# Linear attention and two expert layers on one core: v and state in 64-column slots, gate weights padded to 128 columns, depth-major loads issued two chunks ahead

**Profile.** The page is one execution under the profiler, slowest core; times in us unless marked ns, Lnnn a source line. Parts: engine busy times, 40 slices in busy tenths (PEclk is TensorE's granted clock), DMA queues, the critical chain, the costliest instruction groups (busy, mean ns, idle before and its releaser), DMA issues.

```text
span 889.6 us, 12678 instructions
## 1 busy us (share of the span) xinstructions
PE 816.9 (92%) x4462; PEld 755.0 (85%) x4462; DVE 540.5 (61%) x589; ACT 424.4 (48%) x586; POOL 148.1 (17%) x155
## 2 busy tenths in 40 slices
PE   4989999999972699999757999999999999999997
PEld 3989999999972699999746898899889889988986
DVE  6655444445428466767516677667766775776676
ACT  2322223222220454564416866567567656755771
POOL 4644434434411122121200000000000000000000
PEclk8855555555555799999979999999999999999999
DMA  5654445444203476666520000010010010000100
GB/s 184 207 172 154 131 155 158 137 157 146 91 18 120 145 246 205 222 216 217 185 71 1 9 28 32 4 36 0 35 35 0 35 35 0 35 0 1 36 1 35
DMA packets 36826, 82.26 MB, mean 92 GB/s; under 512 B 4042, under 2 KB 22620, under 8 KB 36802
## 3 DMA queue, kind: packets, MB, share of 16 engines
q1 hardware_dynamic: 30096, 70.79, 24.5%
q0 software_dynamic: 2304, 6.23, 2.0%
q10 hardware_dynamic: 4402, 4.93, 1.6%
HBM read 70.21 MB, written 12.58 MB: 93 GB/s over the span
## 4 chain that ended last, share of the span: by engine, by line
PE 43%; DVE 4%; ACT 2%; issue 1%; ACTq 0%; DVEq 0%
PE ps_h L1336 7%; PE ps_h L1337 7%; PE ps_h L1338 7%; PE ps_res L1352 7%; PE ps_res L1353 7%; PE ps_res L1354 7%; PE ps_h L1327 1%; ACT h L1410 1%; DVE n L1464 1%; DVE n L1462 1%; DVE g_lo L1468 1%; ACT e L1414 0%; DVE g_hi L1466 0%; DVE e L1475 0%; DVE n L1479 0%
## 5 line engine op out<-in xcount | busy, mean ns | idle before, releaser
L1352 PE MATMUL ps_res<-both_hi,g_hi 128*128 128x384 f32 x352 | 120.9, 344 | 4.2 <-DVE g_lo L1454 4.2
L1353 PE MATMUL ps_res<-both_lo,g_hi 128*128 128x384 f32 x352 | 120.3, 342 | 0.0
L1354 PE MATMUL ps_res<-both_hi,g_lo 128*128 128x384 f32 x352 | 120.2, 342 | 0.0
L1410 ACT ACTIVATE h<-ps_h 128x512 f32<-128x512 f32 x96 | 56.6, 598 | 129.3 <-PE ps_h L1338 107.9
L443 ACT ACTIVATE v_bonus<-rows_in,bonus 128x48 f32<-128x48 f32 x192 | 45.9, 321 | 151.3 <-DVE x_out L361 124.4
L1336 PE MATMUL ps_h<-x_hi,both_hi 128*128 128x512 f32 x288 | 114.3, 397 | 1.9 <-DVE x_lo L1440 1.4
L1337 PE MATMUL ps_h<-x_lo,both_hi 128*128 128x512 f32 x288 | 114.2, 397 | 0.0
L1338 PE MATMUL ps_h<-x_hi,both_lo 128*128 128x512 f32 x288 | 114.2, 397 | 0.0
L519 PEld LDWEIGHTS ps_y<-rows_in,att 128*128 128x128 f32 x384 | 81.6, 314 | 4.8 <-issue 4.5
L519 PE MATMUL ps_y<-rows_in,att 128*128 128x48 f32 x384 | 85.2, 393 | 0.0
L1479 DVE SCALAR_TENSOR_TENSOR n<-e 128x2048 f32<-128x2048 f32 x24 | 55.0, 2292 | 45.6 <-ACT e L1414 45.6
(11 more groups left out here) (173 smaller groups left out, 1690.2 us busy)
## 6 DMA issues: line engine op xcount, KB each, us to landing
w_in<-in_moe_w SPq DMA_DIRECT2D x18, 1536.0 KB, 6.8
rows_in<-in_rows_rkv SPq DMA_DIRECT2D x24, 576.0 KB, 4.4
turned_in<-in_turned_rk SPq DMA_DIRECT2D x24, 512.0 KB, 3.5
w_stage<-in_w_pieces SPq DMA_DIRECT2D x24, 256.0 KB, 2.7
x_rows<-x_out ACTq DMA_DIRECT2D x24, 192.0 KB, 4.0
x<-x_rows SPq DMA_DIRECT2D x6, 768.0 KB, 4.6
out_rows<-res SPq DMA_DIRECT2D x24, 192.0 KB, 1.9
x_tok<-x_rows,rows_from POOLq DMA_INDIRECT x20, 4.7
```

The source lines that it names most:

```text
L1352: nc.tensor.matmul(dst, g_hi[:, q % 2, f, toks], wout_hi[:, at, :], start=lead, stop=False)
L1353: nc.tensor.matmul(dst, g_hi[:, q % 2, f, toks], wout_lo[:, at, :], start=False, stop=False)
L1354: mm = nc.tensor.matmul(dst, g_lo[:, q % 2, f, toks], wout_hi[:, at, :], start=False, stop=end)
L1410: nc.scalar.activation(h2[:, q % 2, f, :], ps_h2[f][:], ACT.Copy).then_inc(h2_ready[f], 1)
```

**Timings so far.**

| what | value |
|---|---|
| median of three runs | 896.59 us (894.18 to 902.47) |
| profiled execution | 891.37 us, span 889.6 us |
| TensorE matmul busy, whole span | 816.9 us (92%) |
| VectorE, ScalarE, GpSimd busy | 61%, 48%, 17% |
| mean granted TensorE clock | 0.84 |
| 60 to 120 us | TensorE busy 60.00 us, clock 0.50, DMA share 0.45 |
| 200 to 280 us (end of attention, routing) | TensorE busy 62.96 us, clock 0.50 |
| 420 to 890 us (expert and dense stages) | TensorE busy 441.65 us, clock 0.98 |

**Computes.**

```python
# r, k, v: (4, 8, 768, 48), w, u: (8, 48), all float32
state = np.zeros((B, H, D, D))
for t in range(S):
    cur = np.einsum('bhd,bhe->bhde', u[None] * kt, vt)
    y[:, :, t] = np.einsum('bhd,bhde->bhe', rt, state + cur)
    state = w[None, :, :, None] * state + np.einsum('bhd,bhe->bhde', kt, vt)
x = y.transpose(0, 2, 1, 3).reshape(3072, 384)
# a first expert layer (8 experts, top 1, skip score x @ w_skip, logits x @ w_gate),
# then a dense layer: h = x @ w_in; g = h * tanh(softplus(h)); out = g @ w_out
```

**Change tried.** The token-major load is split: r and k stay packed (`rk_in`), v comes in a load of its own (`v_in`), laid out by the host at 64 columns a head with zeros behind the 48. The state lies in the same 64-column slots with zeros in the rest. So the passes that move v go from 48 to 64 columns (per head) and from 96 to 128 (per pair), and those that move the state from 96 to 128. The gate weights are copied once into a buffer of 128 columns, zeros behind the 9, and the gate passes move 128 columns. Elementwise operations still touch 48 columns a head. SyncE issues the depth-major load for chunk i + 2 where it issued the one for chunk i, ahead of the token-major loads of chunk i; the ring still has three buffers.

```diff
-        rows_in = sb("rows_in", [P, RING, 3, DM])
+        rk_in = sb("rk_in", [P, RING, 2, DM])
+        v_in = sb("v_in", [P, RING, H * SLOT])
...
-        state = sb("state", [P, 2, PAIRS * 2 * D])
+        state = sb("state", [P, 2, PAIRS, 2, SLOT])
...
+            def turned(i, n):
+                sp.wait_ge(dec_ready, done(i - RING))
+                sp.dma_start(turned_in[:, n].rearrange("p a m -> p (a m)"),
+                             turned_rk[bass.ds(i, 1)].rearrange("i p a q t -> (i p) (a q t)")
+                             ).then_inc(turned_loaded[n], 16)
+
+            def batch(b, ahead):
                 for c in range(NC):
                     n = c % RING
                     i = b * NC + c
-                    sp.wait_ge(dec_ready, done(i - RING))
-                    sp.dma_start(turned_in[:, n].rearrange("p a m -> p (a m)"),
-                                 turned_rk[bass.ds(i, 1)].rearrange("i p a q t -> (i p) (a q t)")
-                                 ).then_inc(turned_loaded[n], 16)
+                    if c + 2 < NC or ahead:
+                        turned(i + 2, (c + 2) % RING)
                     sp.wait_ge(y_done, done(i - RING))
...
+                    sp.dma_start(rk_in[:, n].rearrange("p a m -> p (a m)"),
+                                 rows_rk[bass.ds(i, 1)].rearrange("i p a m -> (i p) (a m)")
+                                 ).then_inc(rows_loaded[n], 16)
+                    sp.dma_start(v_in[:, n], rows_v[bass.ds(i, 1)].rearrange("i p m -> (i p) m")
                                  ).then_inc(rows_loaded[n], 16)
...
+            turned(0, 0)
+            turned(1, 1)
+            with sp.Fori(0, B - 1) as b:
+                batch(b, True)
+            batch(B - 1, False)
...
+            nc.scalar.activation(gate_wide[:, :, 0:G], gate_w[:], ACT.Copy).then_inc(wide_ready, 1)
...
                 for q in range(PAIRS):
-                    cols = slice(q * 2 * D, (q + 1) * 2 * D)
+                    cols = slice(q * P, (q + 1) * P)
                     mm = nc.tensor.matmul(ps_kv[:, cols], k_dec[:, c % 2, q, :, :].rearrange("p g d -> p (g d)"),
-                                          rows_in[:, n, 2, cols], start=True, stop=True)
+                                          v_in[:, n, cols], start=True, stop=True)
...
-                    mm = nc.tensor.matmul(ps_y[:, cols], rT[:, c % 3, q * P:(q + 1) * P], state[:, c % 2, cols],
+                    cols = slice(q * P, (q + 1) * P)
+                    mm = nc.tensor.matmul(ps_y[:, cols], rT[:, c % 3, cols],
+                                          state[:, c % 2, q].rearrange("p g d -> p (g d)"),
...
-                        cols = slice(h * D, (h + 1) * D)
-                        mm = nc.tensor.matmul(ps_y[:, cols], att[:, c % 2, g, q * P:(q + 1) * P], rows_in[:, n, 2, cols],
+                        cols = slice(h * SLOT, (h + 1) * SLOT)
+                        mm = nc.tensor.matmul(ps_y[:, cols], att[:, c % 2, g, q * P:(q + 1) * P], v_in[:, n, cols],
...
-                    mm = nc.tensor.matmul(ps_gate[:, bass.ds((i + 2) * G, G)], xT[:, c % 2, j * P:(j + 1) * P],
-                                          gate_w[:, j, :], start=(j == 0), stop=(j == KT - 1))
+                    mm = nc.tensor.matmul(ps_gate[:, bass.ds((i + 2) * G, P)], xT[:, c % 2, j * P:(j + 1) * P],
+                                          gate_wide[:, j, :], start=(j == 0), stop=(j == KT - 1))
```

More of the change, by code:

```diff
@@ L29, with build @@
 P = 128
-def build(nc, turned_rk, rows_rkv, w_pieces, w_slots, r, k, v, w, u, w_skip, w_gate, w1, w2, out):
+def build(nc, turned_rk, rows_rk, rows_v, w_pieces, w_slots, r, k, v, w, u, w_skip, w_gate, w1, w2, out):
     B, H, S, D = r.shape
@@ L101, in build @@
         w_slot = sb("w_slot", [P, PAIRS])
+        gate_wide = sb("gate_wide", [P, KT, P])
         w_all = sb("w_all", [1, DM])
@@ L110, in build @@
         u_b = sb("u_b", [P, DM])
-        decay = sb("decay", [P, PAIRS, 2 * D])
+        decay = sb("decay", [P, PAIRS, 2, D])
         turned_in = sb("turned_in", [P, RING, 2, PAIRS * P])
-        rows_in = sb("rows_in", [P, RING, 3, DM])
+        rk_in = sb("rk_in", [P, RING, 2, DM])
+        v_in = sb("v_in", [P, RING, H * SLOT])
         rk = sb("rk", [P, DM])
@@ L122, in build @@
         v_bonus = sb("v_bonus", [P, 2, DM])
-        state = sb("state", [P, 2, PAIRS * 2 * D])
-        state_sum = sb("state_sum", [P, PAIRS * 2 * D])
+        state = sb("state", [P, 2, PAIRS, 2, SLOT])
+        state_sum = sb("state_sum", [P, PAIRS, 2, D])
         x_out = sb("x_out", [P, 2, DM])
@@ L138, in build @@
         gate_loaded = sem("gate_loaded")
+        wide_cleared = sem("wide_cleared")
+        wide_ready = sem("wide_ready")
         pool_consts = sem("pool_consts")
@@ L190, in store_done, with rows_done @@
             return b * (16 * NC // 2) + 16 * (c // 2 + 1) + 16
+        def rows_done(b, c):
+            return b * (32 * NC // RING) + 32 * (c // RING + 1)
         def w_load_done(b, c):
@@ L196, in heads, with slots @@
             return ap.rearrange("p (q g d) -> p q g d", q=PAIRS, g=2)
+        def slots(ap):
+            return ap[:].rearrange("p (q g d) -> p q g d", q=PAIRS, g=2)[:, :, :, 0:D]
         def per_head(ap):
@@ L205, in _ @@
             sp.dma_start(w_slot[:], w_slots).then_inc(slots_loaded, 16)
-            with sp.Fori(0, B) as b:
+            def turned(i, n):
[4 more added lines that the diff above has]
+            def batch(b, ahead):
                 for c in range(NC):
@@ L217, in _ @@
                     sp.wait_ge(kd_ready, done(i - RING))
-                    sp.dma_start(rows_in[:, n].rearrange("p a m -> p (a m)"),
-                                 rows_rkv[bass.ds(i, 1)].rearrange("i p a m -> (i p) (a m)")
+                    sp.dma_start(rk_in[:, n].rearrange("p a m -> p (a m)"),
+                                 rows_rk[bass.ds(i, 1)].rearrange("i p a m -> (i p) (a m)")
+                                 ).then_inc(rows_loaded[n], 16)
+                    sp.dma_start(v_in[:, n], rows_v[bass.ds(i, 1)].rearrange("i p m -> (i p) m")
                                  ).then_inc(rows_loaded[n], 16)
@@ L230, in _ @@
             nc.gpsimd.memset(two[:], 2.0).then_inc(pool_consts, 1)
+            nc.gpsimd.memset(gate_wide[:], 0.0).then_inc(wide_cleared, 1)
             pool.wait_ge(pool_consts, 3)
@@ L254, in products @@
                 i = b * NC + c
-                pool.wait_ge(rows_loaded[n], load_done(b, c))
+                pool.wait_ge(rows_loaded[n], rows_done(b, c))
                 pool.wait_ge(rku_ready, done(i - 1))
-                nc.gpsimd.tensor_tensor(rk[:], rows_in[:, n, 0], rows_in[:, n, 1], ALU.mult).then_inc(rk_ready, 1)
+                nc.gpsimd.tensor_tensor(rk[:], rk_in[:, n, 0], rk_in[:, n, 1], ALU.mult).then_inc(rk_ready, 1)
                 pool.wait_ge(rk_ready, done(i))
@@ L264, in next_state @@
                 pool.wait_ge(state_read, carried(b, c - 2))
-                nc.gpsimd.tensor_tensor(state[:, (c + 1) % 2, :], state_sum[:], decay[:].rearrange("p q e -> p (q e)"),
-                                        ALU.mult).then_inc(state_ready, 1)
+                nc.gpsimd.tensor_tensor(state[:, (c + 1) % 2, :, :, 0:D], state_sum[:], decay[:], ALU.mult).then_inc(state_ready, 1)
             def low_half(b, c):
@@ L289, in _ @@
             nc.vector.memset(decay[:], 0.0).then_inc(table_step, 1)
+            nc.vector.memset(state[:, :, :, :, D:SLOT].rearrange("p n q g d -> p (n q g) d"), 0.0).then_inc(table_step, 1)
             nc.vector.memset(k_dec[:, :, :, :, D:SLOT].rearrange("p n q g d -> p (n q g) d"), 0.0).then_inc(table_step, 1)
@@ L336, in summed @@
                 if c == 0:
-                    nc.vector.tensor_copy(state_sum[:], ps_kv[:, 0:DM]).then_inc(sum_ready, 1)
+                    nc.vector.tensor_copy(state_sum[:], slots(ps_kv)).then_inc(sum_ready, 1)
                 else:
-                    nc.vector.tensor_tensor(state_sum[:], ps_kv[:, 0:DM], state[:, c % 2, :], ALU.add).then_inc(sum_ready, 1)
+                    nc.vector.tensor_tensor(state_sum[:], slots(ps_kv), state[:, c % 2, :, :, 0:D], ALU.add).then_inc(sum_ready, 1)
             def decayed_rows(b, c):
@@ L343, in decayed_rows @@
                 i = b * NC + c
-                dve.wait_ge(rows_loaded[n], load_done(b, c))
+                dve.wait_ge(rows_loaded[n], rows_done(b, c))
                 dve.wait_ge(y_done, done(i - 2))
-                nc.vector.tensor_tensor(k_dec[:, c % 2, :, :, 0:D], heads(rows_in[:, n, 1]), k_pow_rows[:, :, :, 0:D],
+                nc.vector.tensor_tensor(k_dec[:, c % 2, :, :, 0:D], heads(rk_in[:, n, 1]), k_pow_rows[:, :, :, 0:D],
                                         ALU.mult).then_inc(kd_ready, 1)
@@ L360, in result @@
                 dve.wait_ge(x_turned, done(i - 2))
-                nc.vector.tensor_tensor(x_out[:, c % 2, :], ps_y[:, 0:DM], v_bonus[:, c % 2, :], ALU.add).then_inc(x_ready, 1)
```

(32 more changed lines are left out.)

**Effect.** Change in run time: -11.2%.

The median fell from 899.53 us to 798.59 us (four executions of each kernel). The ratio is 0.8885, with a 95% interval of 0.8829 to 0.8942.

The account below looks back on a forecast made before the run. The prediction took TensorE at half clock to bound attention. At most 105 us saved over 21 chunks, less about 5 for shorter chunks and some 15 held back, left 85 us: 812 us, range 792 to 846.

Parts of the forecast that it names:

- TensorE's clock came back and stayed: Attention: full clock expected within a chunk or two and held for most of the stage; 11.28 us a chunk becomes 6.3.
- the late depth-major load took the clock: Attention: the clock was lost just after VectorE waited 5.22 us for this load; the change gives about a chunk more lead.
- narrow passes didn't bring it back: Attention: the clock never returned though TensorE had no gap; it ran 48 columns in v passes, 9 in the gate.
- the change must attack both: Attention: loads get about a chunk more lead, and gate, chunk-sum and state passes move 128 columns, to regain the clock.
- the wider passes are nearly free: Attention's widened passes: they cost little; 0.2 us more a chunk allowed, giving 6.3 us a chunk.
- weight loads pace the passes: Attention's TensorE passes: weight loads set their time, 223 ns each at 9 columns and 229 ns at 48.
- The sum: Attention: at most 105 us saved over 21 chunks, less about 5 and some 15 us, leaving 85 us.
- 21 chunks: Attention: about 21 of 24 chunks run at half clock, each going from 11.28 to 6.3 us, at most 105 us saved.
- short chunks: Attention: four chunks at the end of a batch are shorter, taking about 5 us in all off the saving.
- half-clock stretches at the start and after waits: Attention: some 15 us of the saving held back for these.
- The stages behind: Routing and both expert stages, after attention: they keep their times.
- The way to a slower kernel: Attention: clock stays at half, some 1480 added columns a chunk cost 1.2 us, 29 us in all: 925 us; chance 0.04.

**Why the prediction was right.**

Predicted were 812 us (792 to 846) and faster by over 1%; measured were 798.59 us, 11% faster. The prediction's reasoning was that attention is limited by TensorE at half clock, that a late load had taken the clock, and that narrow passes had kept it from coming back.

**The main cause: TensorE's clock came back and stayed.** Before, attention ran from 46 us to its end at 262 us at a granted clock of 0.50 (1.2 GHz), with TensorE busy in 80 of 80 us between 120 and 200 us. After the change the clock reads 1.00 (2.4 GHz) from 30 us to 165 us, and attention ends at 168 us. A chunk takes 6.14 us instead of 11.28 us, attention ends 94.1 us earlier, and the rest of the program follows almost as it did.

**That the late depth-major load took the clock, and narrow passes didn't bring it back: shown for that wait, but a late load is not the only way to be without the clock.** With the widths alone and the loads in their old order, TensorE had the same wait (2.93 us against 2.80 us before) and the clock fell likewise, but it was back within that chunk, and the kernel took 822.25 us against 895.22 us before it. The Trainium skill, "TensorE: Matmul & The Clock Gate", section "HAM oscillation — how this bites in real kernels", tells of such a loss at each wait for a load; the fall behind the wait here agrees. But with the early loads alone one execution (902.42 us) ran passes of half-clock length to the end of attention, though TensorE waited for nothing behind 15 us. With v and state wide, the early loads and the narrow gate, the clock read 0.83 between 120 and 130 us, where TensorE's only wait was 0.40 us. The whole change kept 1.00 through a wait of 1.93 us at 63 us.

**That the change must attack both, the late load and the narrow passes: half right.** With the loads alone the kernel took 884.03 us, 1.5% less. The widths carry most of the gain, 73 us by themselves; the loads add 24 us on top of them. Of the widths either part is enough with the early loads: with the gate alone wider 801.22 us, with v and state alone wider 803.87 us. And the place of the narrow gate counts, which the prediction did not consider: moved behind the last v passes, still at 9 columns and with the old loads, the kernel took 848.16 us against 894.20 us.

**That the wider passes are nearly free: right.** Six gate passes take 0.83 us at full clock with 128 columns; with 9 columns, at the same clock and in the same place, they took 0.76 us in the kernel before. A chunk costs 0.07 us more than the 6.07 us that it took before at full clock; 0.2 us were allowed. The reason given, that weight loads pace the passes, fits these numbers; no run tries it.

**The sum was too cautious, and two of its terms were off in opposite directions.** It let 21 chunks gain the full clock, took off 5 us for short chunks, and held back 15 us for half-clock stretches at the start and after waits. The profiles show 20 chunks, not 21: up to the end of the fourth chunk both kernels keep step (43.85 and 43.77 us), half-clock start included. At the measured 6.14 us, 20 x (11.28 - 6.14) = 103 us, less 5 us for the short chunks, and with the 2.80 us wait gone, about 101 us could be gained. Attention gained 94.1 us, so what went into new waits is about 7 us and not 15; TensorE's waits for VectorE's output rows (x_out) are 3.4 us of them. So attention gained 94 us instead of the 85 us of the sum. The stages behind, which were forecast to stay the same, took 2.7 us more in the two profiled executions. The medians differ by 100.9 us, more than the profiled pair, because the kernel before varies from 889 to 903 us and its profiled execution (891.37 us) was a fast one; that part of the difference was not in the sum.

**The way to a slower kernel** needed the clock to stay at half. It was held at 4%, and none of the six other kernels tried was slower by its median than the one before. Nor do the columns cost what that way assumed: at half clock six gate passes took 1.49 us with 128 columns, with the widths alone, against 1.34 us with 9 columns before.

**What to carry to other kernels.**

Read TensorE's busy share together with its granted clock: an engine that is busy all the time can still be at half speed, and here that cost 94 us of 900. Where many short passes with few columns run at 1.2 GHz, padding them with zero columns, or moving a run of very narrow passes out from between wider ones, is worth a trial, since six passes here took 0.83 us with 128 columns and 0.76 us with 9. Loads far enough ahead come second: alone they gave 1.5%, on top of the wider passes 24 us.

**What the runs showed of the hardware that was not expected.**

**Busy without a grant.** Before the change TensorE had no recorded gap from 60 to 200 us and stayed at 0.50. The Trainium skill, "TensorE: Matmul & The Clock Gate", section "What's actually happening", says that half rate is the default and that activity releases it. In this case a TensorE that the records show as busy without a gap stayed at half rate; moving the 9-column gate passes elsewhere brought the clock back now and then (848.16 us) at the same number of passes and columns.

**The clock column can lag.** In the kernel with the widths alone, the first windows read 1.00 up to 26 us, while TensorE ran the number of passes that it runs at half clock (22 to 23 in 4 us; at full clock it runs about 40):

```profile
18.00:22.00 4.00, 4.00 (x23) 3.66 (x22) 3.46 (x6) 1.72 (x7) 1.57 (x2) 1.00 0.01 2
```

With the early loads alone the column read 1.00 through all of attention, at 50 to 54 passes in each 10 us from 70 to 210 us. So the length or the count of passes should be read beside the column. The same page of the Trainium skill, in "Seeing it yourself", warns that recorded clock events are not to be trusted alone; these rows agree.

**With TensorE faster, VectorE and GpSimd meet more often.** The operation that decays k's rows has a mean of 669 ns before and 1170 ns after, with the same shape; the groups of both kernels over attention, before first:

```profile
L346 DVE TENSOR_TENSOR k_dec<-rows_in,k_pow_rows 128x384 f32<-128x384 f32 x24 | 16.1, 669 | 3.8 <-ACT k_pow_rows L422 3.8
```

```profile
L369 DVE TENSOR_TENSOR k_dec<-rk_in,k_pow_rows 128x384 f32<-128x384 f32 x24 | 28.1, 1170 | 5.4 <-ACT k_pow_rows L449 4.3 <-DMA v_in<-in_rows_v 1.1
```

The timelines show what goes with it. Of these 24 operations, 3 start before the change, and 19 after it, while a GpSimd operation is already running; they take 0.94 to 1.62 us. The other 21 and 5 take 0.54 to 0.56 us, also those during which GpSimd starts. For instance, one that starts at 103.79 us in the kernel after takes 1.35 us, with a GpSimd multiplication running from 103.40 us for 1.33 us. The split has no exception in either kernel, but no run moved GpSimd's work away to try it. Between 58 and 100 us VectorE (38.39 of 42.00 us) is now nearly as busy as TensorE (39.79 us), so the next change to attention has to look at both.
